# Fourth key block's values as six 256-column matmuls with the parts added by VectorE, and four half-tile copies instead of two whole ones

**Trace summary.** How to read it: one execution, slowest core, us unless ns; L and a number is a source line. 1 busy time by engine, 2 the same in 40 slices (tenths; PEclk the granted TensorE clock), 3 DMA queues, 4 the chain that set the end, 5 groups by cost and what they waited for, 6 DMA issues and landing times.

```text
span 638.2 us, 10798 instructions
## 1 busy us (share of the span) xinstructions
PE 629.7 (99%) x3719; PEld 545.7 (86%) x3719; DVE 478.6 (75%) x962; ACT 425.0 (67%) x821; POOL 366.0 (57%) x406
## 2 busy tenths in 40 slices
PE   8999999999999999999999999999999999999998
PEld 6888888978888888888888889989898999999996
DVE  7888888698888888888888885476764686744443
ACT  5998988798886766667879976454544455443432
POOL 6766766544440000000137768999988899978840
PEclk9999999999999999999999999999999999999999
DMA  6735343133331000000111122121214121222101
GB/s 152 179 75 120 83 99 92 34 100 99 100 100 33 1 1 1 1 1 33 34 50 50 50 67 83 34 67 34 66 34 133 34 67 34 67 100 66 34 0 67
DMA packets 81574, 39.50 MB, mean 62 GB/s; under 512 B 42864, under 2 KB 75888, under 8 KB 81520
## 3 DMA queue, kind: packets, MB, share of 16 engines
q1 hardware_dynamic: 79744, 38.29, 21.5%
q10 hardware_dynamic: 1776, 0.52, 0.3%
HBM read 35.13 MB, written 3.15 MB: 60 GB/s over the span
## 4 chain that ended last, share of the span: by engine, by line
PE 89%; DVE 4%; POOL 3%; issue 2%; ACT 2%; POOLq 0%; DVEq 0%; ACTq 0%
PE bank L622 29%; PE bank L623 28%; PE bank L624 28%; POOL probs L557 1%; PE bank L673 1%; DVE probs L1241 1%; PE bank L635 1%; POOL v_pad L572 1%; DVE PT L1226 1%; PE bank L674 1%; DVE qk_t L1207 1%; PE bank L720 0%; ACT probs L971 0%; ACT qk_t L938 0%; DVE den L1319 0%
## 5 line engine op out<-in xcount | busy, mean ns | idle before, releaser
L497 POOL TENSOR_TENSOR W<-wo_st,W 128x512 fp32r<-128x512 f32 x16 | 20.8, 1301 | 143.7 <-ACT W L1083 143.7
L622 PE MATMUL bank<-XS,WR 128*128 128x256 f32 x336 | 95.0, 283 | 0.0
L624 PE MATMUL bank<-XS,WR 128*128 128x256 f32 x336 | 95.0, 283 | 0.0
L623 PE MATMUL bank<-XS,WR 128*128 128x256 f32 x336 | 95.0, 283 | 0.0
L622 PE MATMUL bank<-G,W 128*128 128x512 f32 x192 | 74.9, 390 | 0.8 <-DVE G L1311 0.8
L622 PE MATMUL bank<-W,G 128*128 128x512 f32 (+1 forms) x193 | 75.4, 391 | 0.1
L623 PE MATMUL bank<-W,G 128*128 128x512 f32 (+1 forms) x193 | 75.3, 390 | 0.0
L622 PE MATMUL bank<-X,W 128*128 128x512 f32 x192 | 75.0, 390 | 0.0
L624 PE MATMUL bank<-W,G 128*128 128x512 f32 (+1 forms) x193 | 74.9, 388 | 0.0
L624 PE MATMUL bank<-X,W 128*128 128x512 f32 x192 | 74.8, 389 | 0.0
L623 PE MATMUL bank<-X,W 128*128 128x512 f32 x192 | 74.7, 389 | 0.0
(11 more groups left out here) (148 smaller groups left out, 1817.7 us busy)
## 6 DMA issues: line engine op xcount, KB each, us to landing
stage<-in_moe_w_in_dram SPq DMA_DIRECT2D x64, 256.0 KB, 2.8
stage<-in_moe_w_out_dram SPq DMA_DIRECT2D x16, 256.0 KB, 2.9
wo_st<-in_moe_w_out_dram SPq DMA_DIRECT2D x16, 256.0 KB, 2.6
q_nat<-in_q_dram SPq DMA_DIRECT2D x48, 64.0 KB, 2.2
v_nat<-in_v_dram SPq DMA_DIRECT2D x16, 192.0 KB, 3.1
k_nat<-in_k_dram SPq DMA_DIRECT2D x42, 64.0 KB, 2.2
out_dram<-out SPq DMA_DIRECT2D x5, 256.0 KB, 3.6
out_dram<-h SPq DMA_DIRECT2D x3, 256.0 KB, 3.2
```

The costliest lines, as they stand in the source:

```text
L497: g.tensor_tensor(W[:, 1, f, LO, :], wo_st[:, f % 2, :], W[:, 1, f, HI, :].bitcast(F32), ALU.subtract).then_inc(wo_lo, 1)
L622: pe.matmul(o, wh, mh, start=start, stop=False, skip_group_check=skip)
L623: pe.matmul(o, wh, ml, start=False, stop=False, skip_group_check=skip)
L624: return pe.matmul(o, wl, mh, start=False, stop=stop, skip_group_check=skip)
```

**Starting point.**

- three runs: 640.0, 640.37, 642.55 us (median 640.37)
- profiled execution, its own time: 639.98 us
- its span in the trace: 638.2 us
- granted TensorE clock: 1.00 of full speed in every slice
- busy over the span: PE 99%, PEld 86%, DVE 75%, ACT 67%, POOL 57%
- attention: about the first 112 us; the rest is the MLPs
- from 60 to 90 us: PE busy 29.44 of 30 us, DVE 26.80, ACT 26.61, POOL 20.50

**Reference program.**

```python
scores = 1/sqrt(64) * q @ k.T                       # per head, 768 x 768
keep   = (key < 4) | ((0 <= row - key) & (row - key < 128))
a      = softmax(where(keep, scores, -1e9))
x      = (a @ v).transpose(0, 2, 1, 3).reshape(1536, 512)
h = x @ w_in;  g = (a0 + a1*h + a2*h^2 + a3*h^3) / (1 + |b0|*|h| + |b1|*h^2);  y = g @ w_out
h = y @ w_in2; g = h * sigmoid(1.702*h);                                      out = g @ w_out2
```

**Patch.** For pairs 0 to 6 the fourth key block (kb = 3) is no longer cut at the bank's edge: its 256 columns go with six matmuls into columns 0 to 255 of the second bank. Query columns 512 to 767 then stand in columns 128 to 383 of that bank. VectorE copies the earlier sum of query block 3 out of the first bank (step 3), and after the matmuls it adds to it the first 128 columns of the second bank and writes the sum to the first bank (step 4); TensorE waits for this addition before the sink products of step 5. The last pair keeps twelve matmuls of 128 columns. The second part: the high parts of weight tiles 0 and 1 are copied in halves of 512 columns in step 3 of pairs 1, 2, 3 and 4, behind that step's other copies, and no longer whole (1024 columns) in step 3 of pairs 2 and 4, ahead of its exponentials.

```diff
+    W_HALF_UNITS = (1, 2, 3, 4)
...
+        q3 = place("q3", [P, P])
...
+        def o_cols(c0, n):
+
+            at = c0 % N + (P if c0 >= N else 0)
+            return O_bank[c0 // N][:, at:at + n]
...
                     pe.wait_ge(sk_lo, u + 1)
+                    if u < UNITS - 1:
+                        pe.wait_ge(q3_added, u + 1)
                     for j in range(2):
                         last = sink_values(u, j)
...
-                cuts = [(first_q, n_q)] if first_q // N == (first_q + n_q - 1) // N else [(first_q, P), (first_q + P, P)]
-                for c0, cn in cuts:
+                across = first_q < N < first_q + n_q
+                if across and u < UNITS - 1:
+                    blocks = [(O_bank[1][:, 0:n_q], 0, n_q, True)]
+                elif across:
+                    blocks = [(o_cols(first_q, P), 0, P, False), (o_cols(N, P), P, P, True)]
+                else:
+                    blocks = [(o_cols(first_q, n_q), 0, n_q, kb == 0)]
+                for o, c0, cn, fresh in blocks:
                     for h in range(2):
-                        off = kb * 256 + (c0 - first_q)
-                        o = O_bank[c0 // N][:, c0 % N:c0 % N + cn]
+                        off = kb * 256 + c0
                         last = three(o, vh[:, kb, h, :], vl[:, kb, h, :], PT[:, HI, h, off:off + cn],
-                                     PT[:, LO, h, off:off + cn],
-                                     h == 0 and (kb == 0 or (c0 == N and c0 > first_q)), False, skip=True)
+                                     PT[:, LO, h, off:off + cn], h == 0 and fresh, False, skip=True)
...
+            def w_high_half(job, half):
+                slot = job % 2
+                act.wait_ge(w_loaded[slot], 32 * (job // 2) + 32)
+                op = sc.activation(W[:, half, job, HI, :], stage[:, slot, half * DM:(half + 1) * DM], ACT.Copy)
+                if half == 1:
+                    op.then_inc(w_hi, 1)
...
-                    if u in W_UNITS and n == 3:
-                        w_high(W_UNITS.index(u))
                     if u == 0 and n < 2:
                         qk_high(0, n + 1)
                     exps(u, n)
...
                         v_sinks_high()
+                    if u in W_HALF_UNITS and n == 3:
+                        w_high_half(*divmod(W_HALF_UNITS.index(u), 2))
                     if n == V_AT:
                         v_high(u)
...
+            def copy_third(u):
+                dve.wait_ge(pv_done, NQ * u + NQ // 2)
+                ve.tensor_copy(q3[:, :], o_cols(N - P, P)).then_inc(q3_copied, 1)
+
+            def add_third(u):
+
+                dve.wait_ge(pv_done, NQ * u + NQ // 2 + 1)
+                dve.wait_ge(q3_copied, u + 1)
+                ve.tensor_tensor(o_cols(N - P, P), q3[:, :], O_bank[1][:, 0:P], ALU.add).then_inc(q3_added, 1)
...
                         scale_of(*divmod(gs - 1, NQ))
+                    if n == NQ - 2 and u:
+                        add_third(u - 1)
                     if n == QK_AT[2] + 1 and u:
                         qk_low(u, 2)
...
                         qk_sinks_low(u + 1)
+                    if n == NQ // 2 and u:
+                        copy_third(u - 1)
```

More of the change, by code:

```diff
@@ L233, in attention_and_two_mlps @@
         o_ready = sem("o_ready")
+        q3_copied = sem("q3_copied")
+        q3_added = sem("q3_added")
         cases_zero = sem("cases_zero")
@@ L680, in sink_values @@
                 c0 = (j + 2) * P
-                return pe.matmul(O_bank[c0 // N][:, c0 % N:c0 % N + P], v_ex[:, j, u, :], psk[:, :],
+                return pe.matmul(o_cols(c0, P), v_ex[:, j, u, :], psk[:, :],
                                  start=False, stop=True, skip_group_check=True)
@@ L960, in x_high @@
                 x = X[:, token_blocks(c0, c1), HI, u % PAIRS, u // PAIRS, :]
-                sc.activation(x, O_bank[c0 // N][:, c0 % N:c0 % N + (c1 - c0)].rearrange("p (t c) -> p t c", c=HALF),
+                sc.activation(x, o_cols(c0, c1 - c0).rearrange("p (t c) -> p t c", c=HALF),
                               ACT.Copy).then_inc(x_hi, 1)
@@ L1260, in x_low @@
                 hi, lo = (X[:, token_blocks(c0, c1), j, u % PAIRS, u // PAIRS, :] for j in (HI, LO))
-                ve.tensor_tensor(lo, O_bank[c0 // N][:, c0 % N:c0 % N + (c1 - c0)].rearrange("p (t c) -> p t c", c=HALF),
+                ve.tensor_tensor(lo, o_cols(c0, c1 - c0).rearrange("p (t c) -> p t c", c=HALF),
                                  hi.bitcast(F32), ALU.subtract).then_inc(x_lo, 1)
+            def copy_third(u):
[5 more added lines that the diff above has]
+                ve.tensor_tensor(o_cols(N - P, P), q3[:, :], O_bank[1][:, 0:P], ALU.add).then_inc(q3_added, 1)
             def pick_cases():
```

**Outcome.** Run time stayed within half a per cent, down by 0.34%.

The changed kernel takes 638.12 us (median of eight runs, 637.63 to 639.16) against 640.22 us before (eight runs, 639.99 to 642.55), a ratio of 0.9966 with a 95% interval of 0.9956 to 0.9976: 2.1 us less.

A forecast was written before the change was run, and what follows sets the result against it. TensorE was taken to set the attention's pace, other engines close behind: 640.4 - 4.2 - 0.8 + 2.1 + 0.8 = 638.3 us, set to 637.8 for partly hidden losses, with 8 chances in 10 for 635.2 to 640.6.

The forecast's parts named there:

- Columns nearly free, matmuls not: Attention value products on TensorE: twelve matmuls at 0.11 us become six at 0.12, saving 0.60 us a pair, 4.2 in seven.
- The addition is waited for, 0.3 us a pair: VectorE's late step 4 addition meets TensorE's earlier step 5 value products: 0.3 us waiting or delay a pair, 2.1 in seven.
- The case named as the strongest way to end slower: TensorE waits a full microsecond for VectorE's addition in every pair: 7 x 1.0 lost against 4.2 gained, about 643.7 us.
- Half copies give back 0.8 us: ScalarE's whole weight copies cost 1.7 us in all; halves behind the exponentials delay less, so 0.8 us comes back.
- its 0.60 us count in all seven pairs: TensorE's matmul saving of 0.60 us a pair, taken over the seven changed pairs as 4.2 us if TensorE alone sets pace.
- ScalarE's half copies take 0.2 us a pair: ScalarE's heavy step 3 loses breathing space in the four pairs with a half copy: 0.2 us each, 0.8 in all.
- losses partly hidden: Both losses, 2.1 and 0.8 us, partly fall where TensorE already waits, so the forecast was set at 637.8, not 638.3 us.

**Why the prediction was right in its time and wrong in two of its terms.**

The kernel became faster by 2.1 us (640.22 to 638.12), because in each of seven head pairs TensorE issues six matmuls less and is 0.58 us shorter; that is 4.06 us, of which half arrived. It arrived in pairs 2, 6 and 7 (0.43 to 0.49 us each), and hardly in pairs 3, 4 and 5 (0.10 to 0.14), where TensorE now waits for others. The prediction said 637.8 us, within 635.2 to 640.6, and gave its largest chance, 0.55, to a change within 0.5%; the measured one is 0.34%. The time and the direction were right, and part of the way there was luck.

- **Columns nearly free, matmuls not: right.** The prediction took 0.12 us for a 256-column and 0.11 us for a 128-column matmul, and so 0.60 us a pair. Measured in the chain of waits: 1.29 to 0.71 us, 0.58. With the six matmuls, whole weight copies, and VectorE's copy and addition taken out, undisturbed pairs took 12.67 to 12.69 us against 13.26 before, all of it.
- **The addition is waited for, 0.3 us a pair: wrong.** It ended 0.34 to 0.67 us before TensorE's first use of it, in all seven pairs. VectorE's two operations do cost something, 0.11 us in an undisturbed pair, by another way: they push back the list behind them, and with it the low part of the output, which frees the first output bank for the next pair. The case named as the strongest way to end slower, a wait of a full microsecond in every pair, did not occur; its 643.7 us was also added up wrongly, 640.4 - 4.2 + 7.0 is 643.2.
- **Half copies give back 0.8 us: wrong, the step that failed worst.** The prediction laid the 0.87 us by which two pairs were longer to ScalarE's whole copy of 1.06 us, and let half copies restore about half of it. The half copies alone gave a ratio of 1.0006 (0.9991 to 1.0021), and the six matmuls without them 0.9959 (0.9943 to 0.9976), against 0.9966 with both: nothing came back. The rows that it used gave a length for two pairs together. Split at the pairs' starts, the long ones are 3 and 5 (14.11 us), while the copies stand in 2 and 4 (13.26 and 13.25 us). What fills the time is a row of work on GpSimd, 7.75 us without a gap: its steps 4 and 5 of pairs 2 and 4 each hold half of a weight tile's low part, 1.28 us, between the scalings that TensorE's transposes wait for. With those low parts cut to 8 columns, and ScalarE's copies left alone, pairs 3 and 5 fell from 14.11 to 13.33 and 13.31 us in the kernel before, and from 13.97 to 13.12 in the mean in the changed one. The copy has a share, but not by its own length: GpSimd's row begins when ScalarE's value copy ends, and a weight copy ahead of that one makes it begin late, by 0.42 us with a whole copy in the kernel before (10.88 against 10.46 us after the pair's start). A half copy, moved to where ScalarE has no wait to hide it, made it begin 0.55 us late.
- **A gain off the path.** The prediction let its 0.60 us count in all seven pairs. In pairs 3 and 5 it went into waiting instead: GpSimd's row stood at the same times in both kernels (42.47 and 42.46 to 50.2 us), and TensorE, 0.67 us earlier at the start of pair 3, waited for it 1.08 us instead of 0.44. With the half copies issued behind the value copy, the row began 0.41 us earlier and pairs 3 and 5 fell to 13.50 us. With the low parts cut in both kernels the change still brought only 0.20 and 0.21 us there, for the reason that follows.
- **ScalarE's half copies take 0.2 us a pair: right in kind, sized too small where it shows.** Pair 4 is 13.15 us with them and 12.80 with whole copies, 0.35 us, and the order of the copies makes no difference to it (13.13). In pairs 3 and 5 the same limit seems to lie hidden behind GpSimd's: with the low parts cut they stopped at 13.1 us. The half copy in pair 3 reaches pair 4, which nothing else holds; a whole copy in pair 2 or 4 reaches pairs 3 and 5, which GpSimd's row makes long anyway.
- **A transfer in the first pairs: not foreseen.** Of 0.58 us, 0.28 arrived in pairs 0 and 1, as the first sink product needs values whose transfer lands at about 29.7 us. A kernel without copy and addition shows the wait for it by name (0.36 us); in the changed kernel it is inferred from the times.

The sum: 4.06 us, less 0.89 in pairs 3 and 5, 0.48 in pair 4, 0.30 in pairs 0 and 1, and 0.36 in pairs 2, 6 and 7, is 2.03 us. The prediction's terms were 4.2 and 0.8 gained, 2.1 and 0.8 lost: 2.1 us, and with losses partly hidden 2.6. Its gains were 0.9 us too high and its losses 0.4 us too high (2.4 against 2.03), so the errors partly cancelled; and the largest loss, that in pairs 3 and 5, was not the wait that it had priced.

**What to carry to other kernels.**

Where the leading engine is only some ten per cent ahead of its helpers (here 98% busy against 88 and 90% between 30 and 90 us), shortening it pays in each stage only up to the next engine's own row of work; time the stages one by one, from one engine's same instruction to the next, before a saving is multiplied by their number. A long stage is explained by what ran without a gap up to the moment at which the leading engine began again; here that row was on a third engine and had begun in the stage before. Two things then set its end, when it starts and how long it is, and each is tested alone: here cutting operations out of the row gave about 0.8 us, and moving a copy from ahead of its start 0.47. An added helper operation can cost nothing by being waited for and still cost something by pushing back what stands behind it in its list, here the read that frees a buffer.

**What the runs showed of the hardware.**

- The length of a stage repeats far better than a kernel's time: undisturbed pairs of the unchanged matmul count took 13.25 or 13.26 us in three kernels (pairs 4 and 6), while run times scattered by 0.5 us and more. Differences of 0.1 us, 0.02% of the kernel, can be read in it, with a single profile each. The first two pairs are an exception, as their border moved by 0.25 us.
- GpSimd's subtraction of two 512-column float32 operands takes 1.28 us and of 384 columns 1.01 us, (1.28 - 1.01) / 128 = 2.1 ns a column, and one of 8 columns 0.20 us. The Trainium skill, in section 3.1 (Elementwise — side-by-side cycle accounting) of GPSIMD Engine Reference, states about 2.6 cycles an element at 1.2 GHz; by that page 512 columns are an estimated 1.11 us. The slope of this trace agrees (2.1 ns a column, where 2.6 cycles are an estimated 2.2), and some 0.2 us for each operation come on top.
- A copy or an addition of 128 columns out of PSUM takes VectorE 0.27 to 0.28 us from start to end.
